# Attention's loads of keys, queries and values, and the mixing's first loads, in smaller parts placed at the steps

## The diff under test

`kq` is loaded in four parts per group and kind (256 KB) in place of two (512 KB), `k_in` and `v_in` in two parts (384 KB) in place of one (768 KB). In the beginning, parts of later groups wait for columns of the first solve (`chain`). After it SyncE's queue goes step by step: it waits for `u_ok` of the step and issues one to three loads, with one store of results at a time. The diagonal blocks are issued at the first step of a group. The mixing's tables, first tokens and weight chunks, issued in two rows at the end before, are handed over as a table `ahead` of loads by step of the last group. The bytes moved and the work of the other engines stay as they were; only the counts they wait for are doubled where parts have doubled.

```diff
@@ -154,21 +154,23 @@
         def coupling(m, rows):
             return ps_ga[m % 2][rows, 0:HU * H].rearrange("p (u c) -> p u c", c=H)
-        def sync(sp, tokens_ahead, weights_ahead, first_batch):
-            def load_kq(g, s):
-                for c in range(2):
-                    us = slice(HU * c, HU * c + HU)
-                    sp.dma_start(kq[g % 4][:, s, us],
-                                 kq_g[g].rearrange("h d (s u t) -> (h d) s u t", s=2, t=C)[:, s, us]).then_inc(
-                                     kq_in[g % 4][s][c], 16)
-            def load_k(g):
-                sp.dma_start(k_in[g % 2][:].rearrange("p u d -> p (u d)"), k_g[g]).then_inc(k_ld[g % 2], 16)
-            def load_v(g):
-                sp.dma_start(v_in[g % 2][:].rearrange("p u d -> p (u d)"), v_g[g]).then_inc(v_ld[g % 2], 16)
+        def sync(sp, ahead, first_batch):
+            def load_kq(g, s, p):
+                us = slice(QU * p, QU * p + QU)
+                sp.dma_start(kq[g % 4][:, s, us],
+                             kq_g[g].rearrange("h d (s u t) -> (h d) s u t", s=2, t=C)[:, s, us]).then_inc(
+                                 kq_in[g % 4][s][p // 2], 16)
+            def load_k(g, c):
+                us = slice(HU * D * c, HU * D * c + HU * D)
+                sp.dma_start(k_in[g % 2][:].rearrange("p u d -> p (u d)")[:, us], k_g[g, :, us]).then_inc(k_ld[g % 2], 16)
+            def load_v(g, c):
+                us = slice(HU * D * c, HU * D * c + HU * D)
+                sp.dma_start(v_in[g % 2][:].rearrange("p u d -> p (u d)")[:, us], v_g[g, :, us]).then_inc(v_ld[g % 2], 16)
             def results(g, b):
                 at = P * (G + G // 2 - 1 - g if g >= G // 2 else g)
@@ -182,41 +184,58 @@
                 for a in range(4):
                     sp.dma_start(g_diag[quarter(a)], gram_sb[g % 4][quarter(a), a % 2]).then_inc(diag_in, 16)
-            load_kq(0, 0)
+            for p in range(4):
+                load_kq(0, 0, p)
             sp.dma_start(beta[:].rearrange("p g t -> p (g t)"), beta_g).then_inc(beta_in, 16)
-            load_kq(0, 1)
-            load_kq(1, 0)
-            load_kq(1, 1)
-            load_v(0)
-            load_k(0)
-            load_kq(2, 0)
-            load_kq(2, 1)
-            load_v(1)
-            load_k(1)
+            for p in range(4):
+                load_kq(0, 1, p)
+            for p in range(4):
+                load_kq(1, 0, p)
+            sp.wait_ge(glane_ok, 1)
+            for p in range(4):
+                load_kq(1, 1, p)
             diagonal(1)
-            for g in range(G):
-                for b in range(NB if g else 0):
-                    results(g - 1, b)
-                if g + 3 < G:
-                    if g:
+            for p in range(4):
+                sp.wait_ge(chain, 10 + 4 * p)
+                load_kq(2, 0, p)
+            for c in range(2):
+                sp.wait_ge(chain, 30 + 6 * c)
+                load_v(0, c)
+            for c in range(2):
+                sp.wait_ge(chain, 42 + 6 * c)
+                load_k(0, c)
+            for k in range(STEPS):
+                g, n = k // N, k % N
+                if k and k < STEPS - 2:
+                    sp.wait_ge(u_ok, k)
+                if n == N - 1 and g + 1 < G:
+                    results(g, 0)
+                if g and n < NB - 1:
+                    results(g - 1, n + 1)
+                if n == 0 and g + 2 < G:
+                    diagonal(g + 2)
+                if n < 2 and g + 2 < G:
+                    for p in ((2 + n,) if g else (2 * n, 2 * n + 1)):
+                        load_kq(g + 2, 1, p)
+                if n < 2 and g + 1 < G:
+                    if g and n == 0:
+                        sp.wait_ge(preset_ok, p_count(N * g - 1) - 1)
+                    load_v(g + 1, n)
+                if 2 <= n < 6 and g + 3 < G:
+                    if g and n == 2:
                         sp.wait_ge(y_done, N * g)
-                    load_kq(g + 3, 0)
-                if g + 2 < G:
-                    diagonal(g + 2)
-                if g + 3 < G:
-                    load_kq(g + 3, 1)
-                if g and g + 1 < G:
-                    sp.wait_ge(preset_ok, p_count(N * g - 1) - 1)
-                    load_v(g + 1)
-                    sp.wait_ge(s_done, N * g)
-                    load_k(g + 1)
-                if g == G - 2:
-                    tokens_ahead(sp)
-            weights_ahead(sp)
+                    load_kq(g + 3, 0, n - 2)
+                if n in (3, 5) and g + 1 < G:
+                    if g and n == 3:
+                        sp.wait_ge(s_done, N * g)
+                    load_k(g + 1, n // 4)
+                if n >= 6 and g + 3 < G:
+                    load_kq(g + 3, 1, n - 6)
+                for load in ahead.get(k - N * (G - 1), ()):
+                    load(sp)
             sp.wait_ge(y_ok, STEPS - NB + 1)
             first_batch(sp, y_sb[:, 0].rearrange("p r h e -> p (r h e)"))
-            results(G - 1, 0)
-            for b in range(1, NB):
+            for b in range(NB):
                 results(G - 1, b)
         def gpsimd(pool, tokens_clear):
@@ -228,7 +247,7 @@
             def scaled(g):
-                pool.wait_ge(v_ld[g % 2], 16 * (g // 2) + 16)
+                pool.wait_ge(v_ld[g % 2], 32 * (g // 2) + 32)
                 pool.wait_ge(norm_ok, g + 1)
                 pool.wait_ge(chain, g * LINKS + 2 * AHEAD + 4)
                 pool.tensor_tensor(v_in[g % 2][:], v_in[g % 2][:], norm[:].unsqueeze(2).broadcast_to([P, U, D]),
@@ -397,7 +416,7 @@
                 m = turn[what, g, p]
                 bank_free(m)
                 if p % 2 == 0:
-                    pe.wait_ge(kq_in[g % 4][0 if what == "g" else 1][p // 2], 16 * (g // 4) + 16)
+                    pe.wait_ge(kq_in[g % 4][0 if what == "g" else 1][p // 2], 32 * (g // 4) + 32)
                 for j in range(QU):
                     for lo in HEADS:
                         x = kq[g % 4][lo:lo + C, :, QU * p + j]
@@ -501,7 +520,7 @@
                         if j0 >= 2:
                             pe.wait_ge(s_ok, j0 - 1)
                         if m == 0:
-                            pe.wait_ge(k_ld[g % 2], 16 * (g // 2) + 16)
+                            pe.wait_ge(k_ld[g % 2], 32 * (g // 2) + 32)
                         for j in range(PR):
                             for lo in HEADS:
                                 rows = slice(lo, lo + C)
@@ -834,26 +853,28 @@
         def load_weights(sp, c):
             sp.dma_start(staged(c), weight_chunk(c)[0]).then_inc(w_in[c % NS], 16)
-        def tokens_ahead(sp):
+        def tables_ahead(sp):
             sp.wait_ge(x_zero, 1)
             for t, src in ((tc_sb, tc), (ts_sb, ts)):
                 sp.dma_start(t[:], src.rearrange("j p k -> p j k")).then_inc(tab_in, 16)
             for t, src in ((cd_sb, cd), (sd_sb, sd)):
                 sp.dma_start(t[:], src).then_inc(cols_in, 16)
-            sp.wait_ge(att["y_out"][0], 16 * (last_group - 1))
-            for place, source in token_pieces(0)[0:XE - 2]:
+        def tokens_ahead(sp, first, last):
+            sp.wait_ge(att["y_out"][0], 16 * (last_group if last == XE else last_group - 1))
+            for place, source in token_pieces(0)[first:last]:
                 sp.dma_start(place, source).then_inc(x_early, 16)
-        def weights_ahead(sp):
-            sp.wait_ge(att["y_out"][0], 16 * last_group)
-            for place, source in token_pieces(0)[XE - 2:XE]:
-                sp.dma_start(place, source).then_inc(x_early, 16)
+        def weights_ahead(sp, c):
             sp.wait_ge(att["y_done"], att["n"] * last_group)
             sp.wait_ge(att["s_done"], att["n"] * last_group)
-            for c in range(NS):
-                load_weights(sp, c)
+            load_weights(sp, c)
+        ahead = {-2: (tables_ahead,), -1: (lambda sp: tokens_ahead(sp, 0, 3),), 0: (lambda sp: tokens_ahead(sp, 3, XE - 2),),
+                 1: (lambda sp: tokens_ahead(sp, XE - 2, XE),)}
+        for c in range(NS):
+            ahead[2 + c] = (lambda sp, c=c: weights_ahead(sp, c),)
         def first_batch(sp, results):
```

More of the change, by code:

```diff
@@ L1364, in mixer @@
                 "results": B * TT + 2}
-        return (sync, gpsimd, scalar, tensor, vector), (tokens_ahead, weights_ahead, first_batch, tokens_clear), done
+        return (sync, gpsimd, scalar, tensor, vector), (ahead, first_batch, tokens_clear), done
 def gated(nc, sems, mix, x2_scr, w_in, wsp_t, b_row, w_out, out, stage, w_in_s):
@@ L1836, in program @@
         stage = sems.enter_context(nc.sbuf_tensor("stage", [P, 4, 4 * D], F32, side="right"))
-        mix, (tokens_ahead, weights_ahead, first_batch, tokens_clear), mix_done = mixer(
+        mix, (mix_ahead, first_batch, tokens_clear), mix_done = mixer(
             nc, sems, att_done, x_scr, dram["tc"], dram["ts"], dram["cd"], dram["sd"], dram["w_ch1"], dram["w_ch2"],
@@ L1844, in _ @@
             def _(sp):
```

(2 more changed lines are left out.)

## The program it belongs to

```python
# q, k, v: (4, 8, 768, 48), beta: (4, 8, 768)
k_n = k / (norm(k, axis=-1) + 1e-06)
for t in range(S):
    kt, vt, bt = k_n[:, :, t], v[:, :, t], beta[:, :, t, None]
    y[:, :, t] = einsum('bhd,bhde->bhe', q[:, :, t], state)
    v_old = einsum('bhde,bhd->bhe', state, kt)
    state = state + bt[..., None] * einsum('bhd,bhe->bhde', kt, vt - v_old)
x = y.transpose(0, 2, 1, 3).reshape(4, 768, 384)
# mixing: u = x + real(fft over tokens and features), layer norm,
#         u + relu(un @ w_ch1) @ w_ch2     (384 x 1536, 1536 x 384)
# gated:  relu(x @ w_in), layer norm of one half, mixing by w_spatial,
#         gate, @ w_out
```

## The kernel as it stood

| what | value |
|---|---|
| median of 3 runs | 908.84 us (908.68 to 915.16) |
| profiled execution, its own time | 913.28 us |
| its span in the trace | 911.5 us |
| PE busy (share of the span) | 837.3 us (92%) |
| DVE busy | 477.4 us (52%) |
| ACT busy | 301.5 us (33%) |
| POOL busy | 199.2 us (22%) |
| mean granted TensorE clock | 0.927 |
| bytes moved by DMA | 65.13 MB, mean 71 GB/s |

### One profiled run, no edit

One profiled execution on the slowest core, in us unless ns is written; L12 is line 12 of the kernel. 1 busy time (PEld: TensorE's weight loads), 2 busy tenths in 40 slices (PEclk: granted clock), 3 DMA queues, 4 the chain that ended last, 5 costly groups with the idle time before them and its releaser, 6 DMA issues.

```text
span 911.5 us, 24639 instructions
## 1 busy us (share of the span) xinstructions
PE 837.3 (92%) x10634; PEld 811.5 (89%) x10634; DVE 477.4 (52%) x1092; ACT 301.5 (33%) x654; POOL 199.2 (22%) x167
## 2 busy tenths in 40 slices
PE   6378889899986799999999999999999999999998
PEld 6268888898885799999999999999889999899898
DVE  5999987979465574424442543433542432432421
ACT  4147374656532212211111211123441331331422
POOL 3123122031200530800270010000132222132231
PEclk9657787987978799999999999999999999999999
DMA  9600506134145121022000201201510010000001
GB/s 362 164 37 23 202 30 196 37 106 140 64 160 165 53 63 59 18 70 69 17 9 9 69 17 49 78 16 64 194 53 27 26 52 26 26 0 26 27 1 53
DMA packets 32889, 65.13 MB, mean 71 GB/s; under 512 B 3673, under 2 KB 25506, under 8 KB 32802
## 3 DMA queue, kind: packets, MB, share of 16 engines
q1 hardware_dynamic: 32802, 63.85, 20.8%
HBM read 46.86 MB, written 14.16 MB: 67 GB/s over the span
## 4 chain that ended last, share of the span: by engine, by line
PE 60%; issue 21%; DVE 11%; ACT 4%; POOL 2%; DMA 1%; SPq 1%; POOLq 0%; ACTq 0%; DVEq 0%
PE m_ps_h L1090 12%; PE g_ps_v L1601 11%; PE m_ps_d L1090 10%; PE ps_ga L404 4%; PE g_ps_y L1601 3%; PE ps_y L495 3%; PE ps_y L490 3%; DVE t_lane L584 2%; DVE prod L580 2%; PE ps_u L473 2%; PE ps_r L455 2%; POOL g_vn_lo L1498 2%; PE g_ps_u L1601 2%; PE ps_s L508 2%; ACT tt L327 2%
## 5 line engine op out<-in xcount | busy, mean ns | idle before, releaser
L1090 PE MATMUL m_ps_h<-m_unt_hi,m_w_hi 128*128 128x256 f32 x432 | 122.3, 283 | 2.8 <-DVE m_unt_lo L1280 2.1
L1090 PE MATMUL m_ps_h<-m_unt_lo,m_w_hi 128*128 128x256 f32 x432 | 121.4, 281 | 0.0
L1090 PE MATMUL m_ps_h<-m_unt_hi,m_w_lo 128*128 128x256 f32 x432 | 121.4, 281 | 0.0
L1286 DVE SCALAR_TENSOR_TENSOR m_h_lo<-m_ps_h,m_h_hi 128x512 fp32r<-128x512 f32 x72 | 49.8, 692 | 107.0 <-ACT m_h_hi L990 107.0
L1090 PE MATMUL m_ps_d<-m_w_hi,m_h_hi 128*128 128x384 f32 x288 | 97.6, 339 | 0.0
L1090 PE MATMUL m_ps_d<-m_w_hi,m_h_lo 128*128 128x384 f32 x288 | 96.4, 335 | 0.0
L1090 PE MATMUL m_ps_d<-m_w_lo,m_h_hi 128*128 128x384 f32 x288 | 96.3, 334 | 0.0
L990 ACT ACTIVATE m_h_hi<-m_ps_h 128x512 fp32r<-128x512 f32 x72 | 43.1, 598 | 150.8 <-PE m_ps_h L1090 150.8
L1090 PEld LDWEIGHTS m_ps_h<-m_unt_hi,m_w_hi 128*128 128x128 f32 x432 | 82.0, 190 | 3.4 <-DVE m_unt_lo L1280 2.5
L1090 PEld LDWEIGHTS m_ps_h<-m_unt_hi,m_w_lo 128*128 128x128 f32 x432 | 83.1, 192 | 0.0
L1090 PEld LDWEIGHTS m_ps_h<-m_unt_lo,m_w_hi 128*128 128x128 f32 x432 | 82.1, 190 | 0.0
(11 more groups left out here) (220 smaller groups left out, 1947.6 us busy)
## 6 DMA issues: line engine op xcount, KB each, us to landing
kq<-kq_g SPq DMA_DIRECT2D x24, 512.0 KB, 7.0
v_in<-v_g SPq DMA_DIRECT2D x6, 768.0 KB, 8.7
k_in<-k_g SPq DMA_DIRECT2D x6, 768.0 KB, 10.6
x_scr<-y_sb SPq DMA_DIRECT2D x24, 192.0 KB, 1.9
stage<-w_ch SPq DMA_DIRECT2D x6, 768.0 KB, 8.7
x_scr<-m_x_sb SPq DMA_DIRECT2D x24, 192.0 KB, 1.9
g_x<-x_scr SPq DMA_DIRECT2D x24, 192.0 KB, 4.4
out<-g_y SPq DMA_DIRECT2D x24, 192.0 KB, 1.9
```

What stands on the lines that cost most here:

```text
L1090: last = pe.matmul(out, first[x], second[y], start=(k == 0 and m == 0), stop=(k == n - 1 and m == 2))
L1286: dve.scalar_tensor_tensor(h_lo[:, 2 * g:2 * g + 2].rearrange("p f t -> p (f t)"), ps_h[g % 2][:, :], 0.0, h_hi[:, 2 * g:2 * g + 2].rearra ...
```

## A guess before measuring

From 89 us to attention's end the prediction saw TensorE and ScalarE's small copies as the bound, before that VectorE's solves of the first two groups. 908.8 - 7 (standstills) - 1 (clock) gave about 901 us, range 893 to 909.

## Measured

The edit saved 1.1% of the run time.

The changed kernel takes 900.67 us (median of 4 runs, 899.30 to 902.45) against 910.38 us before (4 runs): a ratio of 0.9886, 95% interval 0.9842 to 0.9930. The forecast was 901 us, in a range of 893 to 909.

The account below looks back on a forecast made before the run.

Parts of the forecast that it names:

- Bursts and standstills: TensorE's idle stretches, 2.13 us from 107.44 and 2.71 us from 254.28, are instructions arriving late behind bulk data.
- Three quarters of 9.1 us: TensorE's waits without releaser before result, residual and score matmuls, 92 to 262 us, total 9.1 us; 7 us come back.
- One microsecond of clock: TensorE keeps its higher clock because less idleness stands before the next matmuls; 1 us, an estimate.
- VectorE's 8.8 us for nothing: VectorE's 8.8 us waiting for diagonal blocks goes, but VectorE is by then ahead of TensorE; counted as 0.
- The side that did not come: Idle stretches stay; late keys cost TensorE about 1.5 us before gram matmuls at three groups; about 913 us.

## Looking back

### Why the prediction was right

The main cause of the measured 1.1% is this: TensorE stands still much less for want of instructions while megabytes of data are queued ahead of them. From 89 to 260 us its idle time without a releaser fell from 15.0 to 5.7 us. When the loads were put at the new places in their old sizes, the kernel took 899.97 us (0.9864 of before), the whole gain; when they were cut small at the old places, it took 910.16 us (0.9986), none of it.

**Bursts and standstills.** The prediction took TensorE's idle stretches of 2.13 and 2.71 us for instructions that arrive late behind bulk data. The trace bears it out: 2.13 MB of data and no instruction block pass in the 5.5 us up to 107 us, then one block comes and TensorE goes on 2.3 us after the block's start, 1.4 us after its end. In all ten profiled kernels (before, changed and eight variants) each of the 65 standstills over 0.7 us ends 1.20 to 1.68 us after a block. Adding two bursts of 3 MB to the changed kernel brought standstills of 3.71 and 3.38 us back and took the time to 910.79 us.

**Three quarters of 9.1 us.** The prediction took three of TensorE's waits without a releaser, before the result matmuls (3.9 and 1.8 us) and before the residual ones (3.4 us), and counted 7 us of their 9.1 as won. They went to 0.5, 0 and 1.2 us: 7.4 us won. The term was right for the lines it named. It left out three more lines of the same kind, 5.9 us together, of which only 1.9 us were won, and one cost: TensorE's waits for ScalarE's `tt` rose from 2.9 to 4.4 us. These two nearly cancel, which is luck. Of all 15.0 us, 9.3 were won, less than three quarters; one standstill of 1.46 us in the kernel before had only 0.36 MB of data ahead of its block, so not all of them hang on bursts.

**One microsecond of clock.** The prediction counted 1 us for a higher clock behind fewer standstills, as an estimate. In the profiled pair this is far too small: from step 10 to step 47 TensorE's busy time for the same matmuls fell from 152.9 to 145.9 us, 7.0 us, at a mean granted clock of 0.83 and 0.86. But that pair differs by 14.0 us where the medians differ by 9.7. Over whole programs the mean granted clock is 0.931 in the four runs of the changed kernel and 0.931 in the 49 runs of the kernel before that were timed beside the experiments. An estimate: over the ten profiled kernels the busy time of these steps grows by 0.44 us for each us at the lower level, and the runs' mean clocks stand for 123.6 us at that level after, 126.0 before; that is about 1 us. So the size may be right for a typical run, but the mechanism is not shown. The kernel before with only the diagonal blocks issued first kept 14.6 us of idle time without a releaser, and its profile had a mean clock of 0.87 in these steps.

**VectorE's 8.8 us for nothing.** The prediction counted 0 for the earlier diagonal blocks. The kernel before with only that changed took 907.49 us, ratio 0.9976, interval 0.9949 to 1.0003: 2.2 us as the likeliest figure, not told apart from 0, while TensorE's standstills of 2.13 and 2.27 us stayed. No run contradicts taking no credit for the 8.8 us.

**The side that did not come.** Keys issued only one or two steps before their use made TensorE wait nowhere after 80 us. The waits for keys in the changed kernel (8.3 us in 2 pieces, the longest 4.4) lie in the first 40 us, where VectorE's solve sets the pace: step 0 started at 59.48 us against 59.22.

**How close is luck.** That 901 us met 900.67 us to a third of a microsecond says little. The interval of the ratio, 0.9842 to 0.9930, is a gain of 6 to 14 us.

**What stays open.** A block behind a burst starts late, while its own packet takes no longer (0.98 us with over 1.8 MB ahead of it, 1.20 us with under 0.3 MB); what its start waits for, no run separates. With the same 6 MB added in 32 small copies the changed kernel still lost 5.0 us (906.55 us), against 8.7 us in eight copies and 10.5 us in two bursts, so finer traffic lowers the cost but doesn't remove it. The stores of results, now issued one at a time, were moved together with the loads, and no run moves them alone.

### What to carry to other kernels

Where an engine with many short instructions (here 10,634 matmuls, each with a weight load) shows idle time that nothing releases, look at what the DMA queues hold at that moment: a gap between instruction blocks in the DMA view, followed by a standstill, is the sign. A second sign is that the standstill ends shortly after such a block, here 1.20 to 1.68 us. Spread loads over the time in which they may run, even if none is on the path and each keeps its size; cutting them without moving them was worth nothing here. Look at the clock behind a standstill, but don't count on it: 9 of 13 long standstills were followed by the lower level and 4 were not. Take the size of a gain from several runs: the one profiled pair showed 14.0 us, the medians 9.7.

### What the runs showed of the hardware that was not expected

The changed kernel moves the same bytes in 38,074 packets in place of 32,889; the new places with the old sizes are no slower (0.9864 against 0.9886, within each other's intervals), so the packets of the small parts cost nothing that the times show, and save nothing. A DRAM-to-DRAM copy of 768 KB took 4.9 us to land at the fastest, with a 384 KB load issued 3.3 us behind it. Cutting 6 MB of extra traffic from 8 into 32 copies won back only 3.7 of the 8.7 us that the 8 copies had cost, and the intervals of the two overlap. And a standstill of over 2 us was followed by the full clock in 4 of 13 cases, while the lower level also came at 124.8 us of the changed kernel behind only 0.54 us of standstill.
